# First convolution of 64 features on the matrix engine, in the lead-in of a two-layer MoE kernel

**Trace summary.** The page is one execution under the profiler, slowest core; times in us unless marked ns, Lnnn a source line. Parts: engine busy times, 40 slices in busy tenths (PEclk is TensorE's granted clock), DMA queues, the critical chain, the costliest instruction groups (busy, mean ns, idle before and its releaser), DMA issues.

```text
span 2235.5 us, 52659 instructions
## 1 busy us (share of the span) xinstructions
PE 2218.7 (99%) x19504; PEld 2086.1 (93%) x19504; DVE 1812.3 (81%) x2945; ACT 1446.2 (65%) x2547; POOL 0.7 (0%) x5
## 2 busy tenths in 40 slices
PE   7999999999999999999999999999999999999999
PEld 6999999999999999999999999999999999999998
DVE  8978888788887788887888878888778887788876
ACT  5766666666666666666666666666666666666665
POOL 0000000000000000000000000000000000000000
PEclk9999999999999999999999999999999999999999
DMA  3111000110001101101101011010110010110100
GB/s 111 53 34 33 16 26 24 33 33 16 26 24 33 33 18 29 28 24 33 33 14 28 24 33 33 16 26 24 33 33 16 26 30 27 33 27 20 28 17 25
DMA packets 37287, 65.54 MB, mean 29 GB/s; under 512 B 4496, under 2 KB 8592, under 8 KB 37264
## 3 DMA queue, kind: packets, MB, share of 16 engines
q1 hardware_dynamic: 37120, 65.23, 10.7%
q10 hardware_dynamic: 144, 0.01, 0.0%
HBM read 19.08 MB, written 12.58 MB: 14 GB/s over the span
## 4 chain that ended last, share of the span: by engine, by line
PE 98%; DVE 1%; DMA 0%; ACT 0%; issue 0%; SPq 0%; ACTq 0%; DVEq 0%
PE h_ps L228 40%; PE y_ps L228 27%; PE rest_ps L228 18%; PE h_ps L229 6%; PE y_ps L229 4%; PE rest_ps L229 3%; DMA inp<-inp 0%; DVE conv L522 0%; DVE g_lo L566 0%; DVE g L559 0%; ACT g_hi L362 0%; DVE conv_rest L522 0%; DMA tap_raw<-taps 0%; DVE wout L500 0%; SPq L184 0%
## 5 line engine op out<-in xcount | busy, mean ns | idle before, releaser
L228 PE MATMUL h_ps<-inp,win_hi 64*128 64x512 f32 x3072 | 1024.6, 387 | 8.8 <-DMA inp<-inp 5.9
L229 PE MATMUL h_ps<-inp,win_hi 64*128 64x512 f32 x3072 | 1024.6, 387 | 0.0
L362 ACT ACTIVATE g_hi<-g 128x512 fp32r<-128x512 f32 x1024 | 636.6, 633 | 339.4 <-DVE g L561 185.4
L228 PE MATMUL y_ps<-g_hi,wout 64*128 64x512 f32 x2048 | 790.6, 386 | 0.0
L229 PE MATMUL y_ps<-g_hi,wout 64*128 64x512 f32 x2048 | 790.6, 386 | 0.0
L354 ACT ACTIVATE act<-h_ps 128x512 f32<-128x512 f32 x1024 | 554.5, 593 | 354.4 <-PE h_ps L229 350.7
L566 DVE TENSOR_TENSOR g_lo<-g,g_hi 128x512 fp32r<-128x512 f32 x1024 | 687.4, 691 | 107.3 <-ACT g_hi L362 64.8
L228 PEld LDWEIGHTS h_ps<-inp,win_hi 64*128 64x128 f32 x3072 | 566.4, 184 | 51.0 <-issue 7.6
L228 PE MATMUL h_ps<-inp,win_lo 64*128 64x512 f32 x1536 | 594.0, 387 | 0.1
L229 PE MATMUL h_ps<-inp,win_lo 64*128 64x512 f32 x1536 | 594.0, 387 | 0.0
L229 PEld LDWEIGHTS h_ps<-inp,win_hi 64*128 64x128 f32 x3072 | 566.4, 184 | 0.2
(11 more groups left out here) (50 smaller groups left out, 2255.5 us busy)
## 6 DMA issues: line engine op xcount, KB each, us to landing
inp<-inp SPq DMA_DIRECT2D x128, 256.0 KB, 3.5
x_raw<-x_tiles SPq DMA_DIRECT2D x32, 259.0 KB, 3.2
out_tiles<-y SPq DMA_DIRECT2D x32, 256.0 KB, 2.0
x_raw_rest<-x_rest SPq DMA_DIRECT2D x32, 131.0 KB, 3.1
out_tiles<-y_rest SPq DMA_DIRECT2D x32, 128.0 KB, 2.3
stage_in<-w_in_a SPq DMA_DIRECT2D x4, 384.0 KB, 4.2
stage_out<-w_out_a SPq DMA_DIRECT2D x4, 384.0 KB, 4.1
stage_in<-w_in_b SPq DMA_DIRECT2D x4, 384.0 KB, 3.9
```

The costliest lines, as they stand in the source:

```text
L228: nc.tensor.matmul(banks[0][:, :], left[0], right[0], start=start, stop=stop)
L229: return nc.tensor.matmul(banks[1][:, :], left[1], right[1], start=start, stop=stop)
L362: nc.scalar.activation(g_hi[:, c % RING, :], g[:, c % RING, :], ACT.Copy).then_inc(g_hi_ready, 1)
```

**Timings so far.**

| What | Value |
|---|---|
| Time, median of 3 runs | 2237.92 us (2237.91 to 2237.93) |
| The profiled execution | 2237.39 us, span 2235.5 us |
| PE busy | 2218.7 us, 99% |
| DVE busy | 1812.3 us, 81% |
| ACT busy | 1446.2 us, 65% |
| Matmuls | 19504 |

**Computes.**

```python
# x: (4, 4096, 192), weight: (8, 7); all float32
w = np.exp(weight - np.max(weight, axis=-1, keepdims=True))
w = w / (np.sum(w, axis=-1, keepdims=True) + 1e-09)
idx = np.arange(S)[:, None] + np.arange(7)[None, :]       # x_pad: 6 zero rows ahead of x
out = np.einsum('hk,bskhg->bshg', w, x_pad[:, idx, :].reshape(B, S, 7, 8, 24))
x = out.reshape(B * S, 192)
r = np.maximum(x @ moe_w_in, 0.0);  x = (r * r) @ moe_w_out
h = x @ moe2_w_in;                  y = np.maximum(0.01 * h, h) @ moe2_w_out
```

**Patch.**

- The rest part of tile 0's convolution is computed by PE: four fp32 matmuls, each a 128x128 matrix that holds two diagonals of taps, times a copy of x in which the upper half is one token later. ACT makes the diagonals from an identity that GpSimd writes.
- Tile 0 is convolved with the exponentials of the taps; their sum comes from the exponential's own accumulation, and 1/sum is applied when ACT and DVE split the result. The separate normalisation is done by ACT, for the later tiles.
- ACT writes the high part of unit 1 of tile 0; the DMA across carries its low part alone, and its products are the last of the first group.
- In the first phase ACT squares the chunks of four of the eight pairs.
- Tile 1's products begin after the down products of their step, take unit 1 before unit 2, and each wait stands ahead of its own unit; work of the first two phases is put at other steps.
- 6 pairs of zero products stand ahead of the four matmuls and 5 behind, instead of 24.

```diff
-WARM_UP = 24
+WARM_UP = 6
+KEEP_WARM = 5
...
+        SQUARED = (2, 3, 4, 5)
...
+            def copy_first_lo():
+                t = inp[buffer(A, 0)]
+                sp.wait_ge(in_lo_ready[A], 1)
+                for to, of in ((LOW, HIGH), (HIGH, LOW)):
+                    sp.dma_start(t[to, LO, 1, :].bitcast(F32), t[of, LO, 0, :].bitcast(F32)).then_inc(copied[A], 16)
...
-            copy_across(A, 0)
             next_x(1)
-            for q in range(2, QUARTERS):
-                load_in(q)
-                load_out(q)
+            copy_first_lo()
+            load_in(2)
+            load_in(3)
+            load_out(2)
+            load_out(3)
             copy_across(A, 1)
...
-                if p == 0:
-                    pe.wait_ge(in_hi_ready[m], tile + 1)
-                    pe.wait_ge(in_lo_ready[m], tile + 1)
-                    pe.wait_ge(in_rest_hi_ready[m], REST_STEPS[m] * tile + REST_STEPS[m])
-                    pe.wait_ge(in_rest_lo_ready[m], REST_STEPS[m] * tile + REST_STEPS[m])
-                    pe.wait_ge(copied[m], 32 * tile + 32)
+                second = m == A and isinstance(tile, int) and tile == 1
                 pe.wait_ge(h_emptied, n - 2)
-                for k, unit in enumerate((0, 2, 1)):
+                for k, unit in enumerate((0, 1, 2) if second else (0, 2, 1)):
+                    if p == 0 and unit == 0:
+                        pe.wait_ge(in_hi_ready[m], tile + 1)
+                        pe.wait_ge(in_lo_ready[m], tile + 1)
+                    if p == 0 and unit == 1:
+                        pe.wait_ge(copied[m], 32 * tile + 32)
+                    if p == 0 and unit == 2:
+                        pe.wait_ge(in_rest_hi_ready[m], rest_steps(m, tile))
+                        pe.wait_ge(in_rest_lo_ready[m], rest_steps(m, tile))
...
                 step(0, HI, HI, start=True)
+                pe.wait_ge(win_lo_ready, 1)
+                product(A, 0, 0, False, 0, LO, HI)
                 pe.wait_ge(in_lo_ready[A], 1)
                 step(0, HI, LO)
-                pe.wait_ge(win_lo_ready, 1)
-                step(0, LO, HI)
-                pe.wait_ge(copied[A], 32)
+                pe.wait_ge(win_lo_ready, 2)
+                product(A, 1, 0, False, 0, LO, HI)
+                pe.wait_ge(in_across_ready, 2)
                 step(1, HI, HI)
-                step(1, HI, LO)
                 step(1, LO, HI)
-                pe.wait_ge(in_rest_hi_ready[A], REST_STEPS[A])
+                pe.wait_ge(in_rest_hi_ready[A], 1)
                 step(2, HI, HI)
                 step(2, LO, HI)
-                pe.wait_ge(in_rest_lo_ready[A], REST_STEPS[A])
-                for done in step(2, HI, LO, stop=True):
+                pe.wait_ge(in_rest_lo_ready[A], 1)
+                step(2, HI, LO)
+                pe.wait_ge(copied[A], 32)
+                for done in step(1, HI, LO, stop=True):
                     done.then_inc(h_ready, 2)
+
+            def first_rest():
+                pe.wait_ge(x_first_loaded, 16)
+                for j in range(TAP_PAIRS):
+                    pe.wait_ge(diag_ready, j + 1)
+                    done = nc.tensor.matmul(rest_ps[0][:, :], diag[:, j, :], x_raw_first[:, 2 * j:2 * j + TILE],
+                                            start=j == 0, stop=j == TAP_PAIRS - 1)
+                done.then_inc(first_rest_done, 1)
...
-                    elif then:
+                    elif then and not first:
                         then(ahead - PAIRS, n0 + 2 * ahead)
                     down(m, p, n0 + 2 * p, e, first)
+                    if ahead >= PAIRS and first:
+                        then(ahead - PAIRS, n0 + 2 * ahead)
...
+            zero_products(WARM_UP)
+            first_rest()
+            zero_products(KEEP_WARM)
             up_first()
...
+            def square(c, n):          # ACT, in place of DVE's multiply
+                nc.scalar.activation(g[:, c % RING, :], act[:, c % ACT_RING, :], ACT.Square).then_inc(g_ready, 1)
+
+            def exponent(k):
+                nc.scalar.activation(tap_exp[:, k, :], tap_raw[:, k, :], ACT.Exp, bias=tap_neg[:, k:k + 1],
+                                     accum_out=tap_sum[:, k:k + 1]).then_inc(tap_exp_ready, 1)
+
+            def diagonal(j):
+                rows = slice(0, P) if 2 * j + 1 < TAPS else LOW
+                nc.scalar.activation(diag[rows, j, :], ident[rows, :, :], ACT.Copy,
+                                     scale=tap_exp[rows, 2, 2 * j:2 * j + 1]).then_inc(diag_ready, 1)
+
+            def split_first_hi():
+                t = inp[buffer(A, 0)]
+                sc.wait_ge(conv_step[0], TAPS)
+                nc.scalar.activation(t[:, HI, 0, :], conv[:, :], ACT.Copy,
+                                     scale=tap_inv[:, 0:1]).then_inc(in_hi_ready[A], 1)
+                for to, of in ((LOW, HIGH), (HIGH, LOW)):
+                    nc.scalar.activation(t[to, HI, 1, :], conv[of, :], ACT.Copy,
+                                         scale=tap_inv[of, 0:1]).then_inc(in_across_ready, 1)
+                sc.wait_ge(first_rest_done, 1)
+                nc.scalar.activation(t[:, HI, 2, :], rest_ps[0][:, :], ACT.Copy,
+                                     scale=tap_inv[:, 1:2]).then_inc(in_rest_hi_ready[A], 1)
...
+            for k in range(3):
+                exponent(k)
+            for j in range(TAP_PAIRS):
+                diagonal(j)
             split_in_hi(0)
-            split_hi(A, 0)
+            for k in range(2):
+                nc.scalar.activation(tap_w[:, k, :], tap_exp[:, k, :], ACT.Copy,
+                                     scale=tap_inv[:, k:k + 1]).then_inc(tap_w_ready, 1)
             split_out_hi(0)
+            split_first_hi()
             split_in_hi(1)
...
+            invert_sums()
             for k in range(TAPS):
                 conv_tap(0, k, 0)
-            for k in range(2):
-                conv_tap(1, k, 0)
-            split_main_lo(A, 0)
-            split_in_lo(0)
-            for k in range(2, TAPS):
-                conv_tap(1, k, 0)
-            split_rest_lo(A, 0)
+            split_first_in_lo(0)
+            split_first_main_lo()
+            split_first_in_lo(1)
+            split_first_rest_lo()
             split_in_lo(1)
+            split_out_lo(0)
```

More of the change, by code:

```diff
@@ L39, with build @@
 A, B = 0, 1
-def build(nc, x, x_rest, taps, w_in, w_out, out):
+def build(nc, x, x_first, x_rest, taps, w_in, w_out, out):
     tiles, _, width = x.shape
     TAPS = taps.shape[2]
+    TAP_PAIRS = (TAPS + 1) // 2
     PAIRS = w_in[0].shape[1]
@@ L76, in build @@
         tap_unused = sb("tap_unused", [P, 1])
[L77 to L81, removed]
+        tap_raw = sb("tap_raw", [P, 3, TAPS])
+        tap_neg = sb("tap_neg", [P, 3])
+        tap_exp = sb("tap_exp", [P, 3, TAPS])
+        tap_sum = sb("tap_sum", [P, 3])
         tap_den = sb("tap_den", [P, 2])
@@ L84, in build @@
         tap_w = sb("tap_w", [P, 2, TAPS])
+        ident = sb("ident", [P, 2, UNIT])
+        diag = sb("diag", [P, TAP_PAIRS, P])
+        x_raw_first = sb("x_raw_first", [P, width])
         x_raw = sb("x_raw", [P, width])
@@ L112, in build @@
         x_loaded = sem("x_loaded")
+        x_first_loaded = sem("x_first_loaded")
         stage_in_loaded = [sem(f"stage_in_loaded{s}") for s in range(2)]
@@ L118, in build @@
         warm_zeros = sem("warm_zeros")
-        tap_step = sem("tap_step")
+        tap_max_ready = sem("tap_max_ready")
+        tap_exp_ready = sem("tap_exp_ready")
+        tap_inv_step = sem("tap_inv_step")
+        tap_w_ready = sem("tap_w_ready")
+        ident_step = sem("ident_step")
+        diag_ready = sem("diag_ready")
+        first_rest_done = sem("first_rest_done")
+        in_across_ready = sem("in_across_ready")
         conv_step = [sem(f"conv_step{k}") for k in range(2)]
@@ L143, in build, with rest_steps @@
         block = ctx.enter_context(nc.Block())
-        REST_STEPS = [4, 1]
+        def rest_steps(m, tile):
+            return 4 * tile + 1 if m == A else tile + 1
+        IDENT_STEPS = 4
+        SQUARED = (2, 3, 4, 5)
         def first_phase(n, c):
@@ L161, in load_x @@
                 sp.dma_start(x_raw[:, :], x[tile, :, :]).then_inc(x_loaded, 16)
-                sp.dma_start(x_raw_rest[:, :], x_rest[tile, :, :]).then_inc(x_loaded, 16)
+                if not (isinstance(tile, int) and tile == 0):
+                    sp.dma_start(x_raw_rest[:, :], x_rest[tile, :, :]).then_inc(x_loaded, 16)
             def load_in(q):
@@ L166, in load_in @@
                 if q >= 2:
-                    sp.wait_ge(win_lo_ready, q - 1)
+                    sp.wait_ge(win_lo_ready, q)
                 sp.dma_start(stage_in[s][:, :, :, :],
@@ L184, in copy_across @@
                     sp.dma_start(t[to, :, 1, :].bitcast(F32), t[of, :, 0, :].bitcast(F32)).then_inc(copied[m], 16)
+            def copy_first_lo():
[3 more added lines that the diff above has]
```

(193 more changed lines are left out.)

14 lines of the change are left out of this document (1 added, 13 removed).

**Estimate beforehand.** TensorE, busy 99% of the span, was taken as the bound, so only its lead-in could gain: 1.0 + 3.7 + 1 + 4.8, less a little, 10 to 11 us. Predicted 2227.4 us, range 2224.9 to 2231.0.

**After the run.** Slower: a run takes 2.4% more time than it did.

The changed kernel takes 2290.89 us (median of 4 runs, 2290.16 to 2292.41) against 2237.93 us (four runs of the kernel before): 1.0239 times the time before, 95% interval 1.0226 to 1.0252. It is 53 us slower, and the lead-in is not where it is lost.

The account below looks back on a forecast made before the run.

Parts of the forecast that it names:

- Only its lead-in can give time back: Whole span: TensorE is busy 99% of it, and 25 us of the lead-in are lost.
- a pair costs 0.227 us after the change: All phases: rate taken from two phases before the change, 304 pairs of products in 68.91 us.
- The lead-in, forecast to gain 10 to 11 us: Start of the run: 1.0 + 3.7 + 1 + 4.8 us, less a little for fp32 products and ACT's fuller phase.
- 1.0 us at the first product: First real product: unnormalised taps and ACT's hand-over bring it from 10.62 to about 9.7 us.
- 4.7 at the end of the first group of 18 pairs: First group: only its last pair waits for the copy; done at 15.3 us instead of 20, term 3.7.
- 5.7 at the first down product: Before the first down product: the weight split is already done by then, about 1 us.
- 10.5 with tile 1: Tile 1: copy starts near 37 us, lands before TensorE asks near 45; saves 3.5 us plus over 1, term 4.8.
- The first real product of the changed kernel: Lead-in: expected at about 9.7 us, though the four fp32 products may run at low clock and end later.
- ACT's hand-over: Lead-in: with the convolution starting about 0.7 us earlier, it brings the first product to about 9.7 us.
- The low clock that followed both waits: After the copy waits to 15.78 and 53.35 us: products run slow, 0.76 to 0.79 us each against 0.46.
- The feared reload of a function table for the squares: ACT, first phase: four switches there and back at 1.283 us cost 10.3 us; about 2241 us, slower 0.02.
- Two rivals to the addresses: Slower pairs, all run: a mode the fp32 matmuls leave, or the halves' offset set by the lead-in's last wait; no chance given.

**Why the prediction was wrong.**

The main cause: the change moves the moving operands of every product 32 bytes off the boundary on which they started, and TensorE then spaces its pairs of products 233.4 ns apart instead of 226.7, for the whole run. The three new tiles in front of the input tile take 4640 bytes of a partition, 72 x 64 + 32. With only the declarations reordered, so that the input tile `inp` and the rounded activations `g_hi` and `g_lo`, which the products stream, lie where they lay before, the changed kernel took 2227.03 us, 0.9953 times the time before (0.9936 to 0.9970), and its span was 2223.5 us. As changed its span is 2287.9 us. The difference, 64.4 us, over 64 phases of 152 pairs is 6.6 ns a pair: the addresses explain all of the loss, and 12 us of gain stand against it, which leaves the 53 us by which the kernel is slower. In reverse, the kernel before with 32 unused bytes ahead of the input tile, and no other change, took 2302.09 us.

Point by point:

- "Only its lead-in can give time back": true of what the change does, since the products of the later phases are the same. The step that failed is one that the prediction took without saying it: that a pair costs 0.227 us after the change because it cost that before. It cost 0.2334. The 0.227 was measured at the old addresses. A diff that declares a tile changes the addresses of all that are declared behind it. The full diff shows it, if the bytes are added up; the excerpt printed ahead leaves the declarations of the three tiles, `ident`, `diag` and `x_raw_first`, out.
- The lead-in, forecast to gain 10 to 11 us: right as a sum. At equal addresses the end of the third phase came 12.0 us earlier (119.85 instead of 131.86 us), and the time 11.3 us lower (2238.32 in the runs beside it, less 2227.03). The forecast of 2227.4 us is what the changed kernel takes at the addresses of before. That the sum is so close is in part luck, since its terms were off both ways. The forecast put the gain at 1.0 us at the first product, 4.7 at the end of the first group of 18 pairs, 5.7 at the first down product and 10.5 with tile 1. At equal addresses the 1st pair starts 0.2 us earlier (10.46 instead of 10.62), the 18th 5.4 (14.34 instead of 19.72), the 28th, the first down product, 6.3 (17.93 instead of 24.23) and the 153rd, behind tile 1's wait, 13.1 (46.27 instead of 59.33); then a wait for a rounded activation, which ends at 53.27, takes 1.0 back.
- The first real product of the changed kernel was put at 9.7 us and came at 10.29. It was not the fp32 matmuls, which had ended at 9.09: the convolution began 0.5 us earlier (4.08 instead of 4.60) and not 0.7, and ACT's hand-over ended only at 10.04, with the last zero products started at 10.05. The first group of products was put to be done at 15.3 us; its last pair started at 14.27 us and took 0.39, and no pair of it waited for the copy of the low part. Tile 1's products did not wait for their copy at all, where they had waited 3.5 us.
- The low clock that followed both waits is gone: the granted clock was 0.62 of full from 10 to 17.5 us and 0.83 from 50 to 60 us, and is 1.00 in both stretches now.
- The feared reload of a function table for the squares did not come: the first 64 us after the change have one table load of 1283 ns, as before, and a square on ACT took 648 ns.
- Two rivals to the addresses fell. With the four fp32 matmuls replaced by zero products (the rest part of tile 0 left out) the kernel took 2291.49 us in its one run, so they leave no slow mode behind. And the offset between the starts of the two row halves, 30 ns before and 10 ns after, is not the cause, since one offset comes with two rates. At 30 ns a pair took 226.7 ns in the kernel before and 228.9 in the same kernel shifted by 64 bytes; at 10 ns it took 233.4 ns in the changed kernel and 228.9 in the same kernel with 32 bytes of padding ahead of the input tile.

Left open is why an address costs this much: no run shows how TensorE fetches a row. At the granted clock of 1.00, 2.4 GHz, the 6.6 ns are about 16 cycles and the 2.2 ns about 5. The input tile was not shifted alone; that its address counts too is read from the up products, 233.3 ns a pair with all operands shifted by 32 bytes and 230 with `g_hi` and `g_lo` shifted alone. The fast rate was seen at one set of addresses, those of the kernel before. Other multiples of 128, a start 96 bytes past one, other row lengths, and weights off the boundary were not tried.

**What to carry to other kernels.**

Before the time of a change is forecast, add up the bytes that it declares ahead of the tiles that TensorE streams, and keep those where they lay, here on a multiple of 128 bytes of a partition: declare new tiles last, or pad. When every matmul of a run is slower by the same few nanoseconds and no row shows a wait, compare addresses before looking for a wait, a mode or a clock. Read the rate of the steady loop and the end of the lead-in as two numbers; here one gained 12 us, the other lost 64.

**What was not expected of the hardware.**

- The start address of the moving operand sets the pace of fp32r products of 512 columns in 64-row pairs: 226.7 ns a pair on a multiple of 128 bytes, 228.9 ns 64 bytes past it, 233.3 ns 32 bytes past it. The Trainium skill, in "SBUF — State Buffer", section "Operand start alignment", asks only that an operand start at a multiple of its element size, and says that its rule is about legality and not speed. All three starts keep that rule (4-byte elements), and the runs put a speed beside it: between the first and the last lie 64.4 us of 2288.
- The cost reaches the products behind. With `g_hi` and `g_lo`, the operands of the down products, alone off the boundary the down pairs took 233 ns, and the up pairs between them 230 ns, 3 ns more than at the same address among aligned neighbours: 232 ns in the first five of a group, 227 in the last four. Why is not shown.
- ACT and DVE, which read and write the same shifted tiles, showed no difference: 632 and 690 ns for one instruction of the largest groups, against 633 and 691.
